# Query columns of an attention kernel split per partition half and exchanged by SBUF-to-SBUF transfers

### Which function is being tuned?

```python
# q, k, v: (4, 8, 576, 64)
scores = scale * np.matmul(q, k.transpose(0, 1, 3, 2)) + bias
scores = scores - np.max(scores, axis=-1, keepdims=True)
attn = np.exp(scores)
attn = attn / (np.sum(attn, axis=-1, keepdims=True) + 1e-09)
x = rows_of(np.matmul(attn, v))            # (2304, 512)
logits = x @ w_gate
noisy = logits + np.log1p(np.exp(x @ w_noise)) * noise
# the best two experts of a row, softmax over their two logits
for e in range(8):
    out[mask] += top2_w * (np.maximum(x[mask] @ w1[e], 0.0) @ w2[e])
```

### What does the change do?

From the second head on, each partition half of the query buffers holds its own row tiles: the lower half tiles 0, 1 and 4, the upper half tiles 2 and 3 and a padding (`OWN` = 320 columns). GpSimd rounds and subtracts these 320 columns. Then SyncE copies each half's parts to the other half with four SBUF-to-SBUF transfers a head (`swap_q`), two for `qh` and two for `ql`, and TensorE also waits for them (`q_moved`). `QAT` says where each half finds a row tile. The first head keeps its own full buffer `q0raw`. The loads of the queries are three instead of two, of half the bytes together.

```diff
--- before.py
+++ after.py
@@ -65,6 +65,11 @@
 
 C_ID, C_LOW, C_TRI, C_ONE, C_IOTA, C_TOK, C_PAD, C_THR, C_KEEP, C_END = (
     0, 128, 129, 257, 385, 513, 531, 532, 550, 694)
+
+
+OWN = 2 * P + LAST
+QAT = ((0, P, OWN, OWN + P, 2 * P), (OWN, OWN + P, 0, P, OWN + 2 * P))
+QW = 2 * OWN + D
 
 
 def rows(u):
@@ -238,10 +243,11 @@
         bp = work[:, tables + WIDE:tables + WIDE + GQ * STEPS].rearrange("p (x m) -> p x m", x=GQ)
 
         ns = [tmp(f"ns{i}", [P, S]) for i in range(2)]
-        qraw = [tmp(f"qraw{i}", [P, S]) for i in range(2)]
+        q0raw = tmp("q0raw", [P, S])
+        qraw = [tmp(f"qraw{i}", [P, OWN]) for i in range(2)]
         kraw = [tmp(f"kraw{i}", [P, HALF]) for i in range(2)]
-        qh = [tmp(f"qh{i}", [P, NU * P], F32R) for i in range(2)]
-        ql = [tmp(f"ql{i}", [P, NU * P], F32R) for i in range(2)]
+        qh = [tmp(f"qh{i}", [P, QW], F32R) for i in range(2)]
+        ql = [tmp(f"ql{i}", [P, QW], F32R) for i in range(2)]
         kh = [tmp(f"kh{i}", [P, HALF], F32R) for i in range(2)]
         kl = [tmp(f"kl{i}", [P, HALF], F32R) for i in range(2)]
         vs = [tmp(f"vs{i}", [P, NU, D]) for i in range(4)]
@@ -365,6 +371,8 @@
         v_loaded = [sem(f"v_loaded{i}") for i in range(4)]
         qh_done = sem("qh_done")
         q_split = sem("q_split")
+        q_padded = sem("q_padded")
+        q_moved = [sem(f"q_moved{i}") for i in range(2)]
         kh_done = sem("kh_done")
         k_split = sem("k_split")
         s_ready = sem("s_ready")
@@ -472,13 +480,29 @@
             def load_qk(n):
                 if n >= 2:
                     sp.wait_ge(q_split, n - 1)
-                for half in range(2):
-                    sp.dma_start(qraw[n % 2][half * D:(half + 1) * D, :], qT[n, :, :]).then_inc(q_loaded[n % 2], 16)
+                if n == 0:
+                    for half in range(2):
+                        sp.dma_start(q0raw[half * D:(half + 1) * D, :], qT[0, :, :]).then_inc(q_loaded[0], 16)
+                else:
+                    for half in range(2):
+                        sp.dma_start(qraw[n % 2][half * D:(half + 1) * D, 0:2 * P], qT[n, :, half * 2 * P:(half + 1) * 2 * P])\
+                            .then_inc(q_loaded[n % 2], 16)
+                    if n < 3:
+                        sp.wait_ge(q_padded, 2)
+                    sp.dma_start(qraw[n % 2][0:D, 2 * P:OWN], qT[n, :, 4 * P:S]).then_inc(q_loaded[n % 2], 16)
                 if n >= 2:
                     sp.wait_ge(k_split, n - 1)
                 for half in range(2):
                     sp.dma_start(kraw[n % 2][half * D:(half + 1) * D, :], kT[n, :, half * HALF:(half + 1) * HALF])\
                         .then_inc(k_loaded[n % 2], 16)
+
+            def swap_q(n):
+                sp.wait_ge(q_split, n + 1)
+                for part in (qh[n % 2], ql[n % 2]):
+                    sp.dma_start(part[0:D, OWN:OWN + 2 * P].bitcast(F32), part[D:P, 0:2 * P].bitcast(F32))\
+                        .then_inc(q_moved[n % 2], 16)
+                    sp.dma_start(part[D:P, OWN:2 * OWN].bitcast(F32), part[0:D, 0:OWN].bitcast(F32))\
+                        .then_inc(q_moved[n % 2], 16)
 
             load_qk(0)
             load_qk(1)
@@ -506,6 +530,7 @@
             for k in range(1, len(HEADS)):
                 for g in range(GROUPS - LATE, GROUPS):
                     move_heads(g, k)
+            swap_q(1)
 
 
             def store_x(b, a):
@@ -537,6 +562,8 @@
                 sp.dma_start(vs[n % 4][:, :, :], v[n, :, :].rearrange("p (k d) -> p k d", k=NU)).then_inc(v_loaded[n % 4], 16)
                 if 0 < n < B * H - 2:
                     load_qk(n + 2)
+                if 0 < n < B * H - 1:
+                    swap_q(n + 1)
                 if n >= 4:
                     for z in ([n - 4, n + 24] if n < 8 else [n - 4]):
                         sp.dma_start(out[z * ZR:(z + 1) * ZR, :], zeros[0:ZR, :]).then_inc(xz_stored, 16)
@@ -620,13 +647,16 @@
                 if u == 0:
                     pe.wait_ge(q_split, n + 1)
                     pe.wait_ge(k_split, n + 1)
+                    if n:
+                        pe.wait_ge(q_moved[n % 2], 64 * (n // 2 + n % 2))
                 if t >= 2:
                     pe.wait_ge(ttr_done, t - 1)
                 else:
                     pe.wait_ge(bev_done, GROUPS - 2 + t)
                 for i, (qq, kk) in enumerate(((qh, kh), (ql, kh), (qh, kl))):
                     for half in range(2):
-                        mm = nc.tensor.matmul(ps[t % 2][:, half, 0:HALF], qq[n % 2][part(half), u * P:(u + 1) * P],
+                        at = QAT[half][u] if n else u * P
+                        mm = nc.tensor.matmul(ps[t % 2][:, half, 0:HALF], qq[n % 2][part(half), at:at + P],
                                               kk[n % 2][part(half), :], start=i == 0, stop=i == 2)
                         if i == 2:
                             mm.then_inc(s_ready, 1)
@@ -950,11 +980,11 @@
 
             dve.wait_ge(q_loaded[0], 32)
             dve.wait_ge(qh_done, 4)
-            nc.vector.tensor_copy(qh[0][:, 0:S], qraw[0][:, :]).then_inc(qh_done, 1)
+            nc.vector.tensor_copy(qh[0][:, 0:S], q0raw[:, :]).then_inc(qh_done, 1)
             dve.wait_ge(k_loaded[0], 32)
             nc.vector.tensor_copy(kh[0][:, :], kraw[0][:, :]).then_inc(kh_done, 1)
             dve.wait_ge(qh_done, 5)
-            nc.vector.tensor_tensor(ql[0][:, 0:S], qraw[0][:, :], qh[0][:, 0:S].bitcast(F32), ALU.subtract).then_inc(q_split, 1)
+            nc.vector.tensor_tensor(ql[0][:, 0:S], q0raw[:, :], qh[0][:, 0:S].bitcast(F32), ALU.subtract).then_inc(q_split, 1)
             dve.wait_ge(kh_done, 1)
             nc.vector.tensor_tensor(kl[0][:, :], kraw[0][:, :], kh[0][:, :].bitcast(F32), ALU.subtract).then_inc(k_split, 1)
             nc.vector.reduce_sum(fold[:, :], ident.rearrange("p (a j) -> p j a", a=4), AX.X).then_inc(pid_done, 1)
@@ -1567,27 +1597,29 @@
 
         @block.gpsimd
         def _(pool):
+            for i in range(2):
+                nc.gpsimd.memset(qraw[i][:, 2 * P:OWN], 0.0).then_inc(q_padded, 1)
             nc.gpsimd.memset(zeros[:, :], 0.0).then_inc(zero_done, 1)
             for i in range(2):
-                nc.gpsimd.memset(qh[i][:, S:NU * P].bitcast(F32), 0.0).then_inc(qh_done, 1)
-                nc.gpsimd.memset(ql[i][:, S:NU * P].bitcast(F32), 0.0).then_inc(qh_done, 1)
+                nc.gpsimd.memset(qh[i][:, S:QW].bitcast(F32), 0.0).then_inc(qh_done, 1)
+                nc.gpsimd.memset(ql[i][:, S:QW].bitcast(F32), 0.0).then_inc(qh_done, 1)
 
             pool.wait_ge(p_loaded, 32)
             pool.wait_ge(tri_loaded, 16)
 
             def high(n):
                 i = n % 2
-                pool.wait_ge(q_loaded[i], 32 * (n // 2 + 1))
+                pool.wait_ge(q_loaded[i], 48 * (n // 2 + 1) - (16 if i == 0 else 0))
                 if n >= 2:
                     pool.wait_ge(s_ready, 2 * NU * (n - 1))
-                nc.gpsimd.tensor_scalar(qh[i][:, 0:S], qraw[i][:, :], 1.0, 1.0, ALU.mult, ALU.mult).then_inc(qh_done, 1)
+                nc.gpsimd.tensor_scalar(qh[i][:, 0:OWN], qraw[i][:, :], 1.0, 1.0, ALU.mult, ALU.mult).then_inc(qh_done, 1)
                 pool.wait_ge(k_loaded[i], 32 * (n // 2 + 1))
                 nc.gpsimd.tensor_scalar(kh[i][:, :], kraw[i][:, :], 1.0, 1.0, ALU.mult, ALU.mult).then_inc(kh_done, 1)
 
             def qlow(n):
                 i = n % 2
                 pool.wait_ge(qh_done, 4 + n + 1)
-                nc.gpsimd.tensor_tensor(ql[i][:, 0:S], qraw[i][:, :], qh[i][:, 0:S].bitcast(F32), ALU.subtract)\
+                nc.gpsimd.tensor_tensor(ql[i][:, 0:OWN], qraw[i][:, :], qh[i][:, 0:OWN].bitcast(F32), ALU.subtract)\
                     .then_inc(q_split, 1)
 
             def klow(n):
```

### What did one profiled run look like?

One profiled execution on the slowest core, in us unless ns is written; L12 is line 12 of the kernel. 1 busy time (PEld: TensorE's weight loads), 2 busy tenths in 40 slices (PEclk: granted clock), 3 DMA queues, 4 the chain that ended last, 5 costly groups with the idle time before them and its releaser, 6 DMA issues.

```text
span 786.6 us, 18530 instructions
## 1 busy us (share of the span) xinstructions
PE 754.7 (96%) x6658; PEld 614.0 (78%) x6658; DVE 481.4 (61%) x1228; ACT 392.9 (50%) x844; POOL 382.7 (49%) x440
## 2 busy tenths in 40 slices
PE   4887999999999999999999999999999999999995
PEld 2435776776776765979998998998988988988984
DVE  6898898998998897976435344344344344353311
ACT  5997888888888887516233232232232242242200
POOL 0008999899899784045524414423413423423312
PEclk9998999999999999999999999999999999999998
DMA  7785443353353374229814804805715715613213
GB/s 164 215 232 157 115 135 108 105 163 107 105 166 104 92 221 149 64 38 302 270 52 81 267 5 79 267 14 77 257 20 81 246 22 101 225 36 57 42 22 46
DMA packets 51815, 98.49 MB, mean 125 GB/s; under 512 B 12832, under 2 KB 21792, under 8 KB 51744
## 3 DMA queue, kind: packets, MB, share of 16 engines
q1 hardware_dynamic: 40448, 74.55, 30.9%
q0 software_dynamic: 10720, 22.72, 15.3%
q10 hardware_dynamic: 576, 0.29, 0.2%
HBM read 66.38 MB, written 20.53 MB: 110 GB/s over the span
## 4 chain that ended last, share of the span: by engine, by line
PE 81%; DVE 4%; DMA 3%; issue 2%; ACT 1%; POOL 0%; POOLq 0%; DVEq 0%; ACTq 0%
PE ps L799 27%; PE po L816 24%; PE po L711 10%; PE ps L629 9%; PE pt L656 6%; DMA out_rows<-ys,iscat 2%; PE pt L635 2%; PE pt L670 1%; PE pt L643 1%; ACT work L1390 1%; DVE ohlo L1105 1%; DVE hT L1138 0%; DMA xg<-x_rows,rowi 0%; DMA xg<-x_rows,igath 0%; DVE wlo L1013 0%
## 5 line engine op out<-in xcount | busy, mean ns | idle before, releaser
L816 PE MATMUL po<-whi,hT 128*128 128x512 f32 (+1 forms) x640 | 161.2, 396 | 0.1
L799 PE MATMUL ps<-xT,whi 128*128 128x310 f32 (+1 forms) x960 | 159.9, 305 | 0.0
L1537 ACT ACTIVATE hT<-ps 128x310 fp32r<-128x310 f32 x112 | 48.2, 430 | 197.6 <-PE ps L799 197.6
L799 PEld LDWEIGHTS ps<-xT,whi 128*128 128x128 f32 x960 | 142.3, 189 | 0.8
L816 PEld LDWEIGHTS po<-whi,hT 128*128 128x128 f32 (+1 forms) x640 | 118.0, 188 | 25.8 <-DVE hT L1138 0.6
L1299 DVE SCALAR_TENSOR_TENSOR hT<-ps,hT 128x310 fp32r<-128x310 f32 x112 | 53.9, 481 | 133.1 <-ACT hT L1537 133.1
L1604 POOL TENSOR_SCALAR work<-work,rcp 128x576 f32<-128x576 f32 (+1 forms) x160 | 117.7, 745 | 20.5 <-DVE rcp L994 19.5
L1390 ACT ACTIVATE work<-ns,nmax 128x576 f32<-128x576 f32 (+1 forms) x160 | 123.1, 770 | 3.3 <-DVE nmax L981 3.1
L981 DVE CUSTOM_DVE_ANT_0 ns<-ps,slab 128x576 f32<-128x576 f32 (+1 forms) x160 | 119.8, 750 | 7.6 <-PE ps L629 5.9
L1646 POOL DMA_INDIRECT xg<-x_rows,igath x38 | 42.0, 1105 | 155.2 <-DVE ys L1314 73.7
L1659 POOL DMA_INDIRECT out_rows<-ys,iscat x35 | 60.2, 1720 | 96.7 <-DMA out_rows<-ys,iscat 66.6
(11 more groups left out here) (182 smaller groups left out, 1097.3 us busy)
## 6 DMA issues: line engine op xcount, KB each, us to landing
wraw<-in_mw SPq DMA_DIRECT2D x64, 512.0 KB, 10.5
slab<-work SPq DMA_DIRECT2D x33, 288.0 KB, 3.7
qraw<-in_qT SPq DMA_DIRECT2D x64, 144.0 KB, 2.8
vs<-in_v SPq DMA_DIRECT2D x32, 160.0 KB, 2.3
out_rows<-zeros SPq DMA_DIRECT2D x32, 152.0 KB
kraw<-in_kT SPq DMA_DIRECT2D x64, 72.0 KB, 2.4
x_rows<-xnat SPq DMA_DIRECT2D x8, 576.0 KB, 4.1
xg<-x_rows,igath POOLq DMA_INDIRECT x38, 3.7
```

The source lines that it names most:

```text
L799: mm = nc.tensor.matmul(ps[n % 4 // 2][:, n % 2, 0:w], w1s[i][pw][:, c, f * P:(f + 1) * P], x[px][:, c, :], start=j == 0 and c == 0, stop= ...
L816: mm = nc.tensor.matmul(po[0:m, (i + t) % 2, :], hT[px][:, at:at + m], w2s[i][pw][:, c, :], start=j == 0 and c == 0, stop=j == 2 and c == ...
```

### How fast was the old version?

| what | value |
|---|---|
| median of 3 runs (lowest to highest) | 788.86 us (786.73 to 789.63) |
| the profiled execution: its own time / its span | 788.83 us / 786.6 us |
| granted TensorE clock, mean | 0.989 |
| PE busy | 754.7 us (96%) |
| DVE / ACT / POOL busy | 481.4 (61%) / 392.9 (50%) / 382.7 us (49%) |
| chain that ended last: PE `ps` L629 (scores) | 9% of the span |
| chain: PE `po` L711 (attention times values) | 10% |
| chain: PE `ps` L799, `po` L816 (experts) | 27%, 24% |
| DMA moved | 98.49 MB, mean 125 GB/s |

### What did the forecast say?

The prediction took TensorE's matmuls to set the attention stage's pace. Late transfers would add 1.5 us on each of 30 heads, 45 us, the start one us or none, the expert stage nothing: 833 us, range 814 to 850.

### What happened to the run time?

The edit cost 8.5% of the run time.

| | before | after |
|---|---|---|
| median of 4 runs | 788.23 us (786.73 to 789.63) | 855.16 us (852.19 to 857.93) |
| span of the profiled execution | 786.6 us | 856.0 us |
| granted TensorE clock, mean | 0.989 | 0.973 |
| PE busy / POOL busy | 754.7 / 382.7 us | 772.0 / 361.8 us |
| scores' matmuls, last start | 296.1 us | 365.1 us |

The ratio is 1.0849, 95% interval 1.0806 to 1.0892: 67 us slower. The two profiled executions differ by 69.1 us (857.93 against 788.83), and 69.0 of them are there when the attention stage ends (365.1 against 296.1 us); the expert stage keeps its length.

A forecast was written before the change was run, and what follows sets the result against it.

The forecast's parts named there:

- Time taken off GpSimd is not gained by itself.: Attention stage: TensorE sets the pace, busy for all 60.00 us from 160 to 220 us, so lighter GpSimd work gains nothing alone.
- GpSimd's subtraction of 320 instead of 576 columns falls from 1.43 to about 0.86 us.: GpSimd, attention stage: one subtraction shortens from 1.43 to about 0.86 us, and the rounding shrinks too, all off the path.
- The transfers come late for the next head, and this repeats: Between subtraction and next head's first tile: fourth transfer lands 4.0 us after the subtraction, 1.5 us late, on every head.
- A head takes 8.6 us: Attention stage: 4.6 us from first tile to subtraction's end plus 4.0 for the transfers, instead of 7.06 us a head.
- 1.5 us a head times 30 is 45 us.: Attention stage: the 1.5 us lateness of each head, over 30 heads, adds 45 us.
- At the start one more us or none.: Start of the attention stage: the change adds one us or none there, besides the 45 us.
- The way to the other side: Exchange transfers: landing in under 2.5 us, no wait, time the same or slightly lower, to 786 us; same 0.06, faster 0.04.

### Why was the prediction right on the cause and too low on the time?

The prediction put the time at 833 us; it was 855.16. The main cause of the outcome is that the change closes a ring through TensorE, VectorE, GpSimd, SyncE and the transfers. TensorE computes a head's first tile; only then does VectorE make the reciprocals of the tiles before it; then GpSimd normalises two tiles and subtracts for the next head's queries; then SyncE issues four transfers; and when the fourth has landed TensorE may begin the next head. One turn is 8.98 us in the changed kernel's chain, and a head had taken 7.06 us with TensorE busy throughout. The steps of the ring follow one another, and its turn is longer than TensorE's work on a head, so TensorE, once the engine that set the pace, waits for transfers: 51.7 us in 26 waits.

- **"Time taken off GpSimd is not gained by itself."** Right. With the exchange left out and GpSimd's shorter work kept, the kernel took 790.21 us, 1.0009 of before (0.9995 to 1.0023).
- **GpSimd's subtraction of 320 instead of 576 columns falls from 1.43 to about 0.86 us.** Right: 0.87 us.
- **The transfers come late for the next head, and this repeats, since the subtraction waits behind two normalisations and VectorE's reciprocal.** Right, and shown: with the subtraction alone moved ahead of these normalisations, and all four transfers kept, the time fell from 855.16 to 811.92 us; with only the rounded part's two transfers issued ahead of the subtraction it fell to 819.72 us, 35 us for 1.27 us a turn.
- **A head takes 8.6 us: 4.6 from its first tile to the end of the next subtraction, 4.0 for the transfers.** Too low by 0.38 us, so a head is late by 1.91 us and not by 1.5; this term of the sum was mis-sized. From the first tile's start (184.82) to the end of the next subtraction (189.65) it was 4.83 us. The tile's six matmuls stand in the chain with 0.67 us, where the prediction had counted half of a run of twelve, 0.42. From the subtraction's end to the next first tile's start (180.67 to 184.82, one turn earlier) it was 4.15 us: the issues start 0.60 us apart instead of 0.55, and 0.25 us pass from the landing to TensorE, while the landing itself took 2.08 instead of 2.3.
- **1.5 us a head times 30 is 45 us.** This is the product that failed. Between the third and the last subtraction (28 distances) the changed kernel took 267.7 us, the one before 207.9: 59.9 us more. It is made of three parts: 28 x (8.97 - 7.06) = 53.5 for the undisturbed turn; 16.6 for turns longer than that, up to 11.69 us; less 10.2, because the kernel before had also heads longer than 7.06, 7.42 in the mean. The prediction took an undisturbed head on both sides. So of the 14.9 us over the predicted 45, 8.5 are the size of the undisturbed turn and 6.4 the irregular turns. The ring has no slack, so a late landing lengthens it: the last transfer, mostly at 2.1 us, took 3.2 to 3.9 us in five turns of the chain. Transfers added to the kernel before, with nobody waiting for them before two heads later, cost 9.4 us.
- **At the start one more us or none.** Wrong, and the second term that failed: 7.1 us. Before the second head SyncE had five loads and six pieces of the bias in its program ahead of the first exchange, and issued without a pause from 62.06 to 71.58 us. The subtraction was done at 63.0, its first transfer issued at 69.09, and TensorE waited 8.1 us. Whether the first exchange issued ahead of them gives this back wasn't run. 59.9 + 7.1 = 67.0 us; with 0.7 ahead of the first subtraction and 1.3 behind the last that is the 69.0 us by which the last scores of the two profiled executions differ (the medians differ by 66.9).
- **The way to the other side, a landing under 2.5 us behind the subtraction.** It did not come: from the subtraction's end to the start of the fourth issue alone it took 1.82 us, and the fourth landed 2.08 us after that.

The start of the changed kernel's exchange in its SyncE timeline, 60 to 130 us (six pieces of the bias, then the exchange):

```profile
65.25 3.78 SPq L518 DMA_DIRECT2D slab<-work  x6
69.09 0.58 SPq L502 DMA_DIRECT2D qh<-qh  x1
```

Part of the 16.6 us is TensorE's clock, as the stretches from one subtraction to the next show (changed kernel; busy us and counts of PE, PEld, DVE, ACT, POOL, clock, DMA share, GB/s):

```profile
227.08:236.06 8.98, 7.31 (x90) 5.31 (x87) 5.65 (x18) 5.35 (x15) 6.08 (x10) 0.87 0.38 100
236.06:247.75 11.69, 11.69 (x142) 7.77 (x140) 8.27 (x28) 6.99 (x19) 6.14 (x10) 0.81 0.32 83
247.75:256.72 8.97, 7.05 (x84) 4.97 (x82) 5.26 (x18) 4.92 (x13) 6.09 (x11) 0.86 0.40 103
256.72:267.22 10.50, 10.50 (x124) 7.33 (x122) 7.82 (x26) 7.56 (x19) 6.09 (x10) 0.80 0.33 87
```

In the turns of 11.69 and 10.50 us TensorE is busy from end to end: here it is itself the limit, at the 1.2 GHz level for part of the time, and the two turns together are 4.2 us over 2 x 8.97. They also hold more work than the turns before them, 142 and 124 matmuls against 90 and 84. By an estimate from the granted clock they hold 11.69 x 0.81 = 9.5 us and 10.50 x 0.80 = 8.4 us at full clock, against a turn of 8.97, so that the clock accounts for about 3.7 of the 4.2 us. The stretches before them had left TensorE idle for a fifth of the time, and the clock fell near the end of the first of them (1.00 from 231 to 233 us, with TensorE busy for 0.89 of the 2 us, and 0.50 from 234 to 235, with it busy throughout). The kernel before had one such fall in its attention stage, between 66 and 74 us, and none from 110 to 280 us, where TensorE was busy for 169.66 of 170 us.

On the time of a landing, the Trainium skill, in "DMA: Bandwidth & Descriptors", section "Anatomy of one DMA", gives a transfer about 2.0 us whatever its size and the bytes at 436 GB/s besides, a fit for transfers issued by GpSimd. By that, 64 KB would take an estimated 2.15 us; the trace has 1.9 to 2.0 us for the transfers of 64 KB and 2.1 to 2.2 us for those of 80 KB, issued by SyncE. That agrees; with two transfers joined to one of 160 KB the landing took 3.1 us, over an estimated 2.4 us, and there the measurement decides.

### What carries over to other kernels?

Before a transfer goes between two steps of a pipeline, follow the consumer's program back to the producer's: if the producer waits, anywhere up its chain, for something that the consumer does one item earlier, the transfer's issue and landing lie in a ring, and as soon as its turn is longer than the busiest engine's work on an item, they are paid on every item, however idle the engines look. Moving the producer ahead of such a wait (here one instruction ahead of two others) gave back 43 of 67 us, and issuing two transfers as soon as their data was ready gave back 35. Price such a ring by its mean turn under the kernel's own traffic, and count what the issuing engine's program holds ahead of the very first transfer.

### What did the runs show of the hardware?

- The issue of a transfer of 64 or 80 KB within SBUF mostly held SyncE for 0.48 to 0.60 us, and with eleven transfers a head of all kinds SyncE was issuing for about 157 of 170 us (the subtraction moved ahead of two normalisations). One transfer with two strided pieces in each partition took 0.64 us to issue, so joining two transfers nearly halved that time; its 160 KB landed in 3.1 us against 2.2 for 80 KB.
- The Trainium skill, in "DMA: Bandwidth & Descriptors", section "Issuing engines are not separate DMA queues", calls the time that a sequencer takes to initiate a transfer usually small relative to the transfer. Here it was 0.60 against 2.1 us, and with four in a row 1.82 us stood before the last one's 2.08; the measurement decides.
- Transfers whose data nobody uses slow the others: with four more a head the query load's landing went from 2.8 to 4.0 us and the value load's from 2.2 to 4.5.
